# Second-batch routing in another order with TensorE filled, block 0 split by chunk, and the last block's product added to the MLP's input by a one-hot matmul

## The chip, the cores and the metric

One NeuronCore of a Trainium2 chip runs the whole program. The metric is the device time of one launch in microseconds (us). The kernel before takes 655.53 us, the median of three runs (655.28 to 655.53).

## The reference, cut to what matters

Sliding-window attention with four sink keys (2 batches, 8 heads, 768 tokens, width 64) feeds a mixture of experts with one expert per token, and that feeds a two-layer MLP. All of it is float32.

```python
x = attn_out.transpose(0, 2, 1, 3).reshape(1536, 512)
xn = x / (norm(x) + 1e-6); en = emb / (norm(emb) + 1e-6)
logits = xn @ en.T / tau                    # 8 experts
expert_idx = argmax(logits, 1); gate_w = softmax(logits)[expert_idx]
for e in range(8):                          # w1[e]: 512x1024, w2[e]: 1024x512
    out[mask_e] = gate_w * (relu(x[mask_e] @ w1[e]) @ w2[e])
h = out @ w_in                              # 512x2048
return maximum(0.01 * h, h) @ w_out         # 2048x512
```

## The kernel before, in words

The program has three stages, and each engine has its own instruction stream, written out by hand and tied together by semaphores. There is no planner.

**Attention** works through 48 units (8 head pairs by 6 query tiles of 128 tokens). A unit's four groups of work are scores (L763), masking and row maximum on VectorE (L1150), the exponential on ScalarE (L569), and transposes and the product with the values on TensorE (L776, L803, L804, L813). Two units make a group, of which there are 24; `group_out` on VectorE divides by the row sums (L1165 to L1173) and writes the tokens to `xc`, which SyncE stores to DRAM (`x_tokens`). The values carry extra columns, so that the router's logits come out of the same product (L1180).

**Routing** turns the logits of 1536 tokens into a list of token numbers by expert. Each expert has 13 slots of 128 places (104 slots). The first batch's 768 tokens are routed while the second batch's attention runs. The second batch is routed at the end of attention (`second_batch`): four tiles of tokens are EARLY and two are LATE. VectorE finds each token's expert (`choose`, L1226 to L1238), TensorE counts ranks with triangular and all-one matrices (L819, L821, L828), VectorE works out slot and place (`placed`, L1288 to L1301), makes one-hot rows (`in_places` L1307, `in_rows` L1313), and TensorE multiplies these to a list (`listed`, L836, float32), which VectorE adds to the first batch's (`ids`, L1348). Interleaved with it, `table` counts the blocks of each expert, and `slots_of_blocks` lists the slot of each block.

**The experts** run in 16 blocks of 128 tokens here. GpSimd gathers a block's rows with an indirect DMA (`x_blk`, L492). TensorE transposes them (L954). Every operand of the large products is split into a high part (ScalarE, rounded to float32r) and a low part (VectorE, the remainder), and a product is three matmuls (L959 hi·hi, L960 and L961 with one low part each). A block is 24 matmuls for the hidden layer, whose transposes go through L983, and 24 for the output. In the first block of each expert ScalarE and VectorE also split the weights of the next expert, in 16 chunks (L637, L1495), while SyncE loads those of the one after (`raw`, L306, L310). The block's result is copied out of PSUM (`y_sb`, L684) and GpSimd scatters it to `y_tokens` in DRAM with an indirect DMA (L498).

**The MLP** runs over three tiles of 512 tokens, each in 16 steps `f`: `mlp_hidden` (12 matmuls), then on ScalarE and VectorE the leaky maximum and the split (L708, L1557, L711, L1559), and `mlp_out` (12 matmuls). Its input is loaded from `y_tokens` by 4 column chunks (`y_in`, L374), transposed (L1017) and split (L697, L1545).

Between the stages stand two handovers. Attention to experts: last group, second routing, gather of block 0, its transposes, its high part as one instruction, its low part as one instruction, first matmul. Experts to MLP: the last block's `y_sb`, its scatter, the wait for that scatter on SyncE (`y_stored`), the loads of `y_in`, transposes, splits, first matmul; TensorE runs 64 filler transposes of the identity there (`keep_busy`, L854), and `w_out`'s first piece is loaded ahead of `y_in`.

## Time and profile before

| what | value |
|---|---|
| median of three runs | 655.53 us |
| profiled execution, its own time | 656.51 us |
| its span, first to last instruction | 654.8 us |
| TensorE busy | 614.4 us |
| granted TensorE clock, mean | 0.987 |

The profiled execution lies 0.98 us above the median of the runs, and 1.7 us of it lie outside the span. A row of a timeline reads: start, duration (both us), engine, line, operation, output and inputs, shape, count, and in brackets how long the engine had been idle and what released it. The clock is given as a share of 2.4 GHz, so 0.50 is the level of 1.2 GHz. A float32r matmul of 512 columns lasts 0.39 us, but a new one starts every 0.23 us.

### The profile page before, as it was taken

Reading aid. Unit: us, or ns where it says so; the run is one execution under the profiler, and the core shown is the slowest. Engines: PE = TensorE matmul, PEld = TensorE weight load, DVE = VectorE, ACT = ScalarE, POOL = GpSimd, SP = SyncE. Lnnn points to the kernel's source line nnn. Section 1 sums busy time; section 2 is a strip of 40 time slices with the busy share of each in tenths; the row PEclk is TensorE's granted clock in tenths of the full one; section 3 lists DMA queues with packets and bytes.
Section 4 is the critical chain, followed back from the end, with each engine's and each line's share of the span. In section 5 each row is a group of like instructions: output and inputs, shape, how many; then the busy total and the mean of one; then the engine's idle time right before and its main releaser. Section 6 shows DMA issues by size and latency. Waiting matters only on the chain.

```text
span 654.8 us, 10705 instructions
## 1 busy us (share of the span) xinstructions
PE 614.4 (94%) x3158; PEld 494.1 (75%) x3159; DVE 313.1 (48%) x858; ACT 288.3 (44%) x591; POOL 77.8 (12%) x185
## 2 busy tenths in 40 slices
PE   1999988993999999999999989999999999999997
PEld 1877666772778878877878868888878888788886
DVE  3567688785781263759144743333422222522222
ACT  1566665770583274768354843333322222422222
POOL 4000010000322222232232300000000000000000
PEclk9999999996899999999999999999999999999999
DMA  6156666532395145839526391000120000100001
GB/s 254 54 210 216 208 200 207 180 99 92 101 345 180 40 145 200 269 134 351 175 95 241 111 298 26 1 0 1 52 77 0 0 0 0 64 0 0 0 0 64
DMA packets 38114, 76.78 MB, mean 117 GB/s; under 512 B 2936, under 2 KB 15224, under 8 KB 37568
## 3 DMA queue, kind: packets, MB, share of 16 engines
q1 hardware_dynamic: 34992, 66.32, 29.5%
q0 software_dynamic: 2800, 9.18, 4.1%
q10 hardware_dynamic: 288, 0.88, 0.4%
q8 instruction: 15, 0.25, 0.2%
q14 instruction: 19, 0.16, 0.1%
HBM read 65.36 MB, written 11.01 MB: 117 GB/s over the span
## 4 chain that ended last, share of the span: by engine, by line
PE 50%; issue 24%; POOLq 8%; DVE 8%; DMA 5%; POOL 2%; DVEq 2%; ACT 1%; SPq 0%; ACTq 0%
PE bank L959 13%; PE bank L961 13%; PE bank L960 13%; PE bank L763 3%; DMA v_flat<-in_v 2%; POOLq L515 2%; PE bank L776 2%; DVE p_sb L1150 2%; PE bank L744 2%; PE bank L804 1%; PE bank L803 1%; POOLq L503 1%; DMA tau_f<-in_tau 1%; POOLq L506 1%; POOLq L512 1%
## 5 line engine op out<-in xcount | busy, mean ns | idle before, releaser
L1557 DVE TENSOR_TENSOR g_sb<-g_sb,bank 128x512 f32<-128x512 f32 x48 | 33.0, 688 | 139.7 <-ACT g_sb L708 139.7
L708 ACT ACTIVATE g_sb<-bank 128x512 f32<-128x512 f32 x48 | 28.7, 598 | 145.7 <-PE bank L961 145.6
L959 PE MATMUL bank<-hiB,gT_hi 128*128 128x512 f32 x192 | 75.3, 392 | 0.5 <-DVE gT_lo L1559 0.2
L959 PE MATMUL bank<-yT_hi,hiA 128*128 128x512 f32 x192 | 75.6, 394 | 0.1
L960 PE MATMUL bank<-yT_lo,hiA 128*128 128x512 f32 x192 | 74.8, 389 | 0.0
L961 PE MATMUL bank<-hiB,gT_lo 128*128 128x512 f32 x192 | 74.8, 389 | 0.0
L960 PE MATMUL bank<-loB,gT_hi 128*128 128x512 f32 x192 | 74.7, 389 | 0.0
L961 PE MATMUL bank<-yT_hi,loA 128*128 128x512 f32 x192 | 74.7, 389 | 0.0
L1495 DVE TENSOR_TENSOR loB<-raw,hiB 128x512 fp32r<-128x512 f32 x80 | 51.2, 687 | 23.4 <-ACT hiB L637 23.3
L637 ACT ACTIVATE hiB<-raw 128x512 fp32r<-128x512 f32 x80 | 45.2, 621 | 11.3 <-issue 11.3
L569 ACT ACTIVATE p_sb<-p_sb,nmax 128x288 f32<-128x288 f32 (+1 forms) x96 | 43.9, 507 | 13.6 <-DVE nmax L1150 13.2
L1559 DVE TENSOR_TENSOR gT_lo<-g_sb,gT_hi 128x512 fp32r<-128x512 f32 x48 | 33.2, 692 | 33.5 <-ACT gT_hi L711 33.5
L1495 DVE TENSOR_TENSOR loA<-raw,hiA 128x512 fp32r<-128x512 f32 x64 | 40.1, 688 | 16.1 <-ACT hiA L637 13.7
L1150 DVE CUSTOM_DVE_ANT_0 p_sb<-bank,mask 128x288 f32<-128x288 f32 (+1 forms) x96 | 37.5, 428 | 21.4 <-PE bank L763 17.4
L763 PE MATMUL bank<-k_sb,q_sb 64*128 64x288 f32 (+1 forms) x192 | 35.1, 443 | 13.5 <-issue 12.0
L581 ACT ACTIVATE pT<-bank 128x256 f32<-128x256 f32 (+1 forms) x96 | 33.4, 387 | 32.5 <-PE bank L776 32.0
L711 ACT ACTIVATE gT_hi<-g_sb 128x512 fp32r<-128x512 f32 x48 | 30.3, 632 | 36.2 <-DVE g_sb L1557 36.2
L1504 DVE TENSOR_TENSOR hT_lo<-bank,hT_hi 128x512 fp32r<-128x512 f32 x32 | 22.1, 690 | 47.2 <-ACT hT_hi L670 41.0
L959 PEld LDWEIGHTS bank<-hiB,gT_hi 128*128 128x128 f32 x192 | 36.0, 188 | 9.5 <-DVE gT_lo L1559 2.2
L959 PEld LDWEIGHTS bank<-yT_hi,hiA 128*128 128x128 f32 x192 | 36.1, 188 | 8.6 <-DVE yT_lo L1545 1.4
L961 PEld LDWEIGHTS bank<-yT_hi,loA 128*128 128x128 f32 x192 | 36.0, 188 | 7.6
L961 PEld LDWEIGHTS bank<-hiB,gT_lo 128*128 128x128 f32 x192 | 36.0, 188 | 7.5
(211 smaller groups left out, 1187.6 us busy)
## 6 DMA issues: line engine op xcount, KB each, us to landing
raw<-in_w SPq DMA_DIRECT2D x32, 1024.0 KB, 6.3
v_flat<-in_v SPq DMA_DIRECT2D x8, 584.0 KB, 8.0
raw<-in_w_in SPq DMA_DIRECT2D x4, 1024.0 KB, 5.3
raw<-in_w_out SPq DMA_DIRECT2D x4, 1024.0 KB, 8.9
vT_sb<-in_vT SPq DMA_DIRECT2D x8, 448.0 KB, 6.7
k_sb<-in_kT SPq DMA_DIRECT2D x7, 480.0 KB, 4.4
x_tokens<-xc SPq DMA_DIRECT2D x24, 128.0 KB, 1.9
y_in<-y_tokens SPq DMA_DIRECT2D x12, 256.0 KB, 4.2
```

Of the source, the lines that this page charges most:

```text
L569: act.activation(p, p, ACT.Exp, bias=nmax[:, 2 * (u % 2) + h:2 * (u % 2) + h + 1], scale=-1.0).then_inc(exp_done, 1)
L581: act.activation(pT[2 * (u % 2) + h][:, at], pT_ps[h][:, at], ACT.Copy).then_inc(pT_done, 1)
L637: act.activation(hi_w[:, j * WCH:(j + 1) * WCH], raw[:, j * WCH:(j + 1) * WCH], ACT.Copy).then_inc(whi_done, 1)
L711: act.activation(gT_hi[f % 2][:, :], g_sb[f % 2][:, :], ACT.Copy).then_inc(ghi_done, 1)
L763: pe.matmul(s_ps[2 * (u % 2) + h][:, 0:w], q_sb[n % 2][rows, i * P:(i + 1) * P], k_sb[n % 2][rows, c:c + w], start=True, stop=True).then_i ...
L959: pe.matmul(ps, lhs_hi, rhs_hi, start=first_, stop=False)
L960: pe.matmul(ps, lhs_hi, rhs_lo, start=False, stop=False)
L961: return pe.matmul(ps, lhs_lo, rhs_hi, start=False, stop=last_)
L1150: dve.tensor_tensor_reduce(p_sb[:, g % 2, at, 0:w], s_ps[at][:, 0:w], m[:, 0:w], -SCALE, 3.0e38, ALU.add, ALU.min, nmax[:, at:at + 1]).the ...
L1495: dve.tensor_tensor(lo_w[:, at], raw[:, at], hi_w[:, at].bitcast(F32), ALU.subtract).then_inc(signal, 1)
L1557: dve.tensor_tensor(g_sb[f % 2][:, :], g_sb[f % 2][:, :], g_ps[f % 2][:, :], ALU.max).then_inc(leaky_done, 1)
L1559: dve.tensor_tensor(gT_lo[f % 2][:, :], g_sb[f % 2][:, :], gT_hi[f % 2][:, :].bitcast(F32), ALU.subtract).then_inc(glo_done, 1)
```

## The change

Five parts, in the order in which they run.

1. **Routing.** `choose` has four steps in place of five (comparison and priority are one instruction per tile, and the differences `z` come later). `region` is gone, as the expert's first row is now part of the rank sums. Four of the early one-hot places are made by ScalarE (`early_places`, four Square and four Relu instructions), and the rows of all EARLY tiles are one VectorE instruction with broadcasts. The list product takes float32r operands. The last group's tokens are written by ScalarE (`last_tokens`). The table's steps 1 to 4 move ahead of `ids`, and the last squares and `slots_of_blocks` move ahead of block 0's low part.
2. **Fillers.** TensorE runs 6, 14, 8, 8, 36 and 4 filler transposes between the steps of routing and after block 0's transposes.
3. **Block 0.** Its four chunks of 128 columns go through transposes, high part and low part one by one, into four PSUM banks, and `hidden` waits per chunk.
4. **Last block.** VectorE works out, once, which rows of the first 512 tokens the last block holds (`last_block`, 6 steps, ahead of its expert loop). Those rows' scatter is sent to unused rows. SyncE stores zeros to the first 512 rows of `y_tokens` at the start, loads `y_in` when the scatter before the last has landed, then `w_out`'s pieces 0 to 2, and piece 3 after the last scatter. TensorE transposes `y_in` into four PSUM banks and adds `y_sb` times a one-hot matrix to each, a float32 matmul of 512 columns per chunk (`last_added`).
5. **MLP.** The 64 fillers go. The first tile's `mlp_hidden(0, 0)` moves out of the loop and later ones to the end of the loop's body. The second batch's gates (`gate_exp(1)`, `inverse_norms(1)`, `gates(1)`) move into the first tile's steps 4, 2 and 6. ScalarE waits for the last scatter after the splits of `y_in`.

```diff
+            for t in range(TB // P):
+                sp.dma_start(y_tokens[t * P:(t + 1) * P, :], zeros[:, :]).then_inc(pads_stored, 16)
...
-            load_w_out(0)
-
             total = sp.value_load(itab[0:1, 2 * E:2 * E + 1], min_val=E, max_val=MAXB)
-            sp.wait_ge(y_stored, total * 16 + DMA_AHEAD)
+            sp.wait_ge(y_stored, total * 16 + DMA_AHEAD - 16)
...
-            for piece in range(1, 4):
+            for piece in range(3):
                 load_w_out(piece)
+            sp.wait_ge(split_done[3], 4 * E + AHEAD)
+            sp.wait_ge(y_stored, total * 16 + DMA_AHEAD)
+            src = w_out[12 * P:16 * P, :].rearrange("(c p) f -> p c f", p=P)
+            sp.dma_start(raw[:, 3 * 2048:4 * 2048].rearrange("p (c f) -> p c f", c=4), src).then_inc(raw_in[3], 16)
...
+            def last_tokens():
+
+                g = GROUPS - 1
+                o, r, xs = o_at(g), rden[:, g % 2, :], xc[:, g % XR, :, :]
+                act.wait_ge(evicted, g + 1 + O_AHEAD)
+                act.wait_ge(x_stored[g % XR], 16 * (g // XR) + DMA_AHEAD)
+                for j in range(4):
+                    mm = act.activation(xs[:, j // 2, j % 2 * D:(j % 2 + 1) * D], o[:, j, 0:D], ACT.Copy, scale=r[:, j:j + 1])
+                mm.then_inc(x_done, 1)
+
+            def early_places():
+
+                act.wait_ge(early_slots, 1)
+                for i in range(EARLY.stop):
+                    act.activation(gmask[:, i * P:(i + 1) * P], number[:, :], ACT.Square, scale=-1.0, bias=slot[:, 1, i:i + 1])
+                act.drain()
+                for i in range(EARLY.stop):
+                    act.activation(in_place[:, i, :], gmask[:, i * P:(i + 1) * P], ACT.Relu, scale=back[:, i:i + 1],
+                                   bias=away[:, i:i + 1]).then_inc(early_placed, 1)
...
-            act.wait_ge(xtr_done, 1)
-            act.activation(xT_hi[:, :, :], xT_ps[:, :].rearrange("p (c t) -> p c t", c=CD), ACT.Copy).then_inc(xhi_done, 1)
+            for c in range(CD):
+                act.wait_ge(xtr0_done, c + 1)
+                act.activation(xT_hi[:, c, :], xT0_ps[c], ACT.Copy).then_inc(xhi_done, 1)
...
-            def listed(tiles, first_, last_, placed_before=None):
-
-                for i in range(tiles.start, tiles.stop):
-                    if placed_before is not None:
-                        pe.wait_ge(placed_done, placed_before + i - tiles.start + 1)
-                    mm = pe.matmul(list_ps, in_place[:, i, :], in_row[:, i, :],
-                                   start=(first_ and i == tiles.start), stop=(last_ and i == tiles.stop - 1))
-                return mm
+            def listed(i):
+
+                return pe.matmul(list_ps, in_place[:, i, :], in_row[:, i, :], start=(i == 0), stop=(i == QT - 1))
...
+                keep_busy(6, pT_ps[0])
                 pe.wait_ge(oh_done, 2)
                 ranks_seen(rank_ps)
                 ranks(rank_ps, EARLY, True).then_inc(rank_done, 1)
                 for j in range(EARLY.stop):
                     pe.matmul(late_ps.rearrange("p (i e) -> p i e", e=E)[:, EARLY.stop:, :], ones[:, :],
                               onehot_b[:, j:j + 1, :].to_broadcast([P, QT + 1 - EARLY.stop, E]), start=False, stop=False)
+                keep_busy(14, pT_ps[0])
                 pe.wait_ge(oh_done, 3)
                 ranks(late_ps, LATE, True).then_inc(rank_done, 1)
-                listed(EARLY, True, False, 2 * QT + EARLY.stop)
-                listed(LATE, False, True, 2 * QT + QT + EARLY.stop).then_inc(rows_done, 1)
+                keep_busy(8, pT_ps[0])
+                pe.wait_ge(placed_done, 10)
+                for i in range(EARLY.stop):
+                    pe.wait_ge(early_placed, i + 1)
+                    listed(i)
+                keep_busy(8, pT_ps[0])
+                for i in range(LATE.start, QT):
+                    pe.wait_ge(placed_done, 12 + i - LATE.start)
+                    mm = listed(i)
+                mm.then_inc(rows_done, 1)
+                keep_busy(36, pT_ps[0])
...
+            def first_x_transposed():
+
+                pe.wait_ge(x_done, GROUPS)
+                pe.wait_ge(gathered, 16)
+                for c in range(CD):
+                    pe.transpose(xT0_ps[c], x_blk[:, c * P:(c + 1) * P], ident[:, :]).then_inc(xtr0_done, 1)
+
...
+                                if j == 0:
+                                    pe.wait_ge(xlo_done, k * CD + c + 1)
...
+            def last_added(c):
+
+                pe.matmul(yT0_ps[c][:, :], y_sb[:, c * P:(c + 1) * P], last_at[:, :], start=False, stop=True).then_inc(ytr_done, 1)
+
+            def first_y_transposed(c):
+
+                pe.wait_ge(y_in_done[c], 16)
+                for t in range(TB // P):
+                    pe.matmul(yT0_ps[c][:, t * P:(t + 1) * P], y_in[:, t, c * P:(c + 1) * P], ident[:, :],
+                              is_transpose=True, start=(t == 0), stop=False)
+
...
-            keep_busy(64, bank[6])
             total = pe.value_load(itab[0:1, 2 * E:2 * E + 1], min_val=E, max_val=MAXB)
+            pe.wait_ge(xlo_done, total * CD + CD)
+            first_y_transposed(0)
+            first_y_transposed(1)
+            pe.wait_ge(last_done, 1)
             pe.wait_ge(yev_done, total + 1)
-            pe.wait_ge(xlo_done, total + 1)
-            y_transposed(0, (0, 1))
+            last_added(0)
+            last_added(1)
+            for c in (2, 3):
+                first_y_transposed(c)
+                last_added(c)
             for piece in range(4):
-                pe.wait_ge(split_done[piece], 4 * E + AHEAD)
+                pe.wait_ge(split_done[piece], 4 * E + AHEAD - 2 * (piece == 3))
+            mlp_hidden(0, 0)
...
+            def last_denominators():
+
+                g = GROUPS - 1
+                dve.wait_ge(pv_done, 4 * g + 4 + AHEAD)
+                dve.wait_ge(pvs_done, sink_groups(g) + 1)
+                at = o_at(g)[:, :, D:D + 1].rearrange("p t c -> p (t c)")
+                dve.tensor_scalar(rden[:, g % 2, :], at, 1e-9, None, ALU.add)
...
             def in_places(tiles):
-                for i in tiles:
-                    dve.tensor_scalar(in_place[:, i, :], number[:, :], slot[:, 1, i:i + 1], None,
-                                      ALU.is_equal).then_inc(placed_done, 1)
+                for i in range(tiles.start, tiles.stop):
+                    dve.tensor_scalar(in_place[:, i, :], number[:, :], slot[:, 1, i:i + 1], away[:, i:i + 1],
+                                      ALU.is_equal, ALU.mult).then_inc(placed_done, 1)
             def in_rows(tiles):
-                for i in tiles:
-                    dve.tensor_scalar(in_row[:, i, :], number[:, 0:SLOTS], slot[:, 0, i:i + 1], away[:, i:i + 1],
-                                      ALU.is_equal, ALU.mult).then_inc(placed_done, 1)
-
-            def second_batch(last_group):
-
-                early, late = range(EARLY.start, EARLY.stop), range(LATE.start, LATE.stop)
+                width = [P, tiles.stop - tiles.start, SLOTS]
+                dve.tensor_tensor(in_row[:, tiles, :], number[:, 0:SLOTS].unsqueeze(1).to_broadcast(width),
+                                  slot[:, 0, tiles].unsqueeze(2).to_broadcast(width), ALU.is_equal).then_inc(placed_done, 1)
+
+            def second_batch(grouped):
+
+                g = GROUPS - 1
                 logit_sums(EARLY)
-                for step in range(5):
+                for step in range(2):
                     dve.drain()
                     choose(step, EARLY)
-                last_group()
+                if grouped:
+                    last_denominators()
+                dve.drain()
+                if grouped:
+                    dve.reciprocal(rden[:, g % 2, :], rden[:, g % 2, :])
+                choose(2, EARLY)
+                dve.drain()
+                if grouped:
+                    logits(o_at(g), rden[:, g % 2, :], g % 3, HP - 1)
+                choose(3, EARLY)
                 logit_sums(LATE)
+                dve.drain()
+                choose(0, LATE)
+                dve.drain()
+                choose(1, LATE)
                 dve.wait_ge(rank_done, 2)
-                for step in range(5):
-                    dve.drain()
-                    choose(step, LATE)
-                    placed(step, 1, EARLY, rank_ps)
-                in_places(early)
+                placed(0, 1, EARLY, rank_ps)
+                dve.drain()
+                choose(2, LATE)
+                placed(1, 1, EARLY, rank_ps)
+                dve.drain()
+                choose(3, LATE)
+                placed(2, 1, EARLY, rank_ps)
+                dve.drain()
+                placed(3, 1, EARLY, rank_ps)
+                dve.tensor_tensor(back[:, EARLY], token[:, QT:QT + EARLY.stop], slot[:, 1, EARLY], ALU.subtract)
+                dve.drain().then_inc(early_slots, 1)
+                in_rows(EARLY)
                 dve.wait_ge(rank_done, 3)
-                for step in range(4):
-                    placed(step, 1, LATE, late_ps)
-                    if step == 0:
-                        table(0)
-                    else:
-                        in_rows(early[step - 1:step])
-                    dve.drain()
-                placed(4, 1, LATE, late_ps)
-                in_rows(early[3:])
-                in_places(late)
-                dve.drain()
-                in_rows(late)
-                for step in range(1, 3):
-                    table(step)
-                    dve.drain()
+                placed(0, 1, LATE, late_ps)
+                table(0)
+                dve.drain()
+                placed(1, 1, LATE, late_ps)
+                table(1)
+                dve.drain()
+                placed(2, 1, LATE, late_ps)
+                table(2)
+                dve.drain()
+                placed(3, 1, LATE, late_ps)
+                in_rows(LATE)
+                dve.drain()
+                in_places(LATE)
+                table(3)
+                dve.drain()
+                table(4)
                 dve.wait_ge(rows_done, 2)
-                dve.tensor_tensor(ids[:, :], list_ps, list_0[:, :], ALU.add).then_inc(ids_done, 1)
-                for step in range(3, 7):
+                dve.tensor_tensor(ids[:, :], list_0[:, :], list_ps, ALU.subtract).then_inc(ids_done, 1)
+                dve.drain()
+                for step in range(5, 7):
                     table(step)
                     dve.drain()
                 dve.drain().then_inc(table_done, 1)
+                differences()
+                if grouped:
+                    dve.wait_ge(x_done, GROUPS)
+                    for last in (GROUPS - 2, GROUPS - 1):
+                        squares(xc[:, last % XR, :, :], last % 3, HP - 1)
+                square_sums()
+                for step in range(5):
+                    slots_of_blocks(step)
+                    dve.drain()
+                dve.drain().then_inc(slots_done, 1)
...
+            def last_block(step):
+
+                sel, ids_f, moved = in_last, ids_f32, moved_by
+                if step == 0:
+                    dve.tensor_scalar(last_slot[:, :], nblk[:, E - 1:E], 1.0, float((E - 1) * ROWS - 1), ALU.mult, ALU.add)
+                    dve.tensor_copy(ids_f, ids[:, :])
+                elif step == 1:
+                    dve.tensor_scalar(sel, number[:, 0:SLOTS], last_slot[:, 0:1], None, ALU.is_equal)
+                    dve.tensor_scalar(moved, ids_f, float(TB), float(N), ALU.is_lt, ALU.mult)
+                elif step == 2:
+                    dve.tensor_tensor(moved, moved, sel, ALU.mult)
+                    dve.tensor_tensor(sel, sel, ids_f, ALU.mult)
+                elif step == 3:
+                    dve.tensor_reduce(last_id[:, :], sel, AX_X, ALU.add)
+                    dve.tensor_tensor(out_ids[:, :], ids_f, moved, ALU.add)
+                elif step == 4:
+                    dve.tensor_scalar(last_ids[:, :], number[:, 0:TB // P], -float(P), last_id[:, 0:1], ALU.mult, ALU.add)
+                else:
+                    for t in range(TB // P):
+                        dve.tensor_scalar(last_at[:, t * P:(t + 1) * P], number[:, :], last_ids[:, t:t + 1], None, ALU.is_equal)
+
...
-            x_low(0)
-            for step in range(5):
-                slots_of_blocks(step)
-                dve.drain()
-            dve.drain().then_inc(slots_done, 1)
-            for g in (GROUPS - 2, GROUPS - 1):
-                squares(xc[:, g % XR, :, :], g % 3, HP - 1)
-            square_sums()
+            for c in range(CD):
+                dve.wait_ge(xhi_done, c + 1)
+                dve.tensor_tensor(xT_lo[:, c, :], xT0_ps[c], xT_hi[:, c, :].bitcast(F32), ALU.subtract).then_inc(xlo_done, 1)
+            for step in range(6):
+                last_block(step)
+                dve.drain()
+            dve.drain().then_inc(last_done, 1)
```

## Rows read from the trace of the kernel before

**Rows 1.** Windows at both handovers: window, length, busy (count) by engine, clock, DMA share, GB/s:
```profile
150.00:155.00 5.00, 2.22 (x11) 1.96 (x11) 4.37 (x28) 0.00 (x0) 0.00 (x0) 0.81 0.75 237
165.00:170.00 5.00, 5.00 (x13) 3.84 (x13) 2.49 (x8) 0.05 (x1) 2.15 (x4) 0.50 0.06 9
...
376.00:378.00 2.00, 2.00 (x21) 2.00 (x19) 0.36 (x2) 0.76 (x6) 0.00 (x0) 1.00 0.32 121
```

**Rows 2.** Timeline of the second batch's routing, 144 to 157 us:
```profile
146.00 0.62 DVE L1213 TENSOR_REDUCE lg<-lg_all 128x32 f32<-128x256 f32 x1
147.09 0.66 PE L813 MATMUL bank<-v_flat,pT 128*128 128x292 f32 x2
148.65 0.42 DVE L1173 TENSOR_TENSOR xc<-bank,rden 128x256 f32<-128x256 f32 x1
...
151.43 0.87 DVE L1307 TENSOR_SCALAR in_place<-number,slot 128x128 f32<-128x128 f32 x4
155.04 0.58 DVE L1313 TENSOR_SCALAR in_row<-number,slot,away 128x104 f32<-128x104 f32 x2
156.65 0.27 DVE L1348 TENSOR_TENSOR ids<-bank,list 128x104 int32<-128x104 f32 x1 [0.54 <-PE bank L836]
```

**Rows 3.** Timeline of block 0's gather, transposes and splits, 157 to 165 us:
```profile
157.20 1.08 POOL L492 DMA_INDIRECT x_blk<-x_tokens,ids  x1 [11.98 <-DVE ids L1348]
161.57 1.09 PE L954 MATMUL bank<-ident,x_blk 128*128 128x128 f32 x4 [4.96 <-DMA x_blk<-x_tokens,ids]
163.32 0.69 DVE L1499 TENSOR_TENSOR xT_lo<-bank,xT_hi 128x512 fp32r<-128x512 f32 x1 [5.36 <-ACT xT_hi L642]
163.93 0.38 DVE L1272 TENSOR_TENSOR later<-number,kbase 128x224 f32<-128x224 f32 x1
164.16 0.79 PE L959 MATMUL bank<-hiA,xT_hi 128*128 128x512 f32 x1 [1.51 <-DVE xT_lo L1499]
```

**Rows 4.** Timeline of block 0 and block 1's start, 167 to 181 us:
```profile
167.98 0.18 DVE L1218 TENSOR_REDUCE ss<-ss_all 128x6 f32<-128x24 f32 x1
169.95 0.63 ACT L637 ACTIVATE hiB<-raw 128x512 fp32r<-128x512 f32 x1 [6.66 <-issue]
170.25 0.39 PE L961 MATMUL bank<-hiA,xT_lo 128*128 128x512 f32 x1
174.26 0.47 PE L959 MATMUL bank<-hiA,hT_hi 128*128 128x512 f32 x1 [0.64 <-DVE hT_lo L1504]
180.39 0.39 PE L959 MATMUL bank<-hiB,xT_hi 128*128 128x512 f32 x1
```

**Rows 5.** Timeline of the handover to the MLP, 361 to 390 us:
```profile
361.81 1.52 POOL L498 DMA_INDIRECT y_tokens<-y_sb,dcopy  x1 [0.82 <-issue]
368.34 6.19 DVE L1495 TENSOR_TENSOR loA<-raw,hiA 128x512 fp32r<-128x512 f32 x10
371.81 7.15 PE L854 MATMUL bank<-ident 128*128 128x128 f32 x64
372.08 0.60 ACT L684 ACTIVATE y_sb<-bank 128x512 f32<-128x512 f32 x1 [0.23 <-PE bank L961]
374.21 1.21 POOL L498 DMA_INDIRECT y_tokens<-y_sb,dcopy  x1 [0.93 <-issue]
377.18 2.04 SPq L374 DMA_DIRECT2D y_in<-y_tokens  x4
383.25 0.47 PE L959 MATMUL bank<-yT_hi,hiA 128*128 128x512 f32 x1
389.89 0.50 PE L959 MATMUL bank<-hiB,gT_hi 128*128 128x512 f32 x1 [0.16 <-DVE gT_lo L1559]
```

**Rows 6.** DMA issues, 140 to 185 us: KB each, median us to landing:
```profile
y_tokens<-y_sb,dcopy POOLq DMA_INDIRECT x1, 7.5
```

**Rows 7.** Timeline of SyncE's queue, 0 to 24 us, around the store of zeros:
```profile
8.09 0.56 SPq L322 DMA_DIRECT2D x_tokens<-zeros  x1
...
19.85 0.33 SPq L293 DMA_DIRECT2D vT_sb<-in_vT  x1
```

171 lines of the change are left out of this document (96 added, 75 removed).

## The prediction

> **What bounds the kernel now.** I read the page's busy table and its 40 slices first: TensorE is busy almost everywhere, and the only slices with a low granted clock are the two between attention and the experts. Then the windows around both handovers, then the timeline of each. The reader is to see two holes. The first runs from the last product with the values, which ends at 147.75 (147.09 + 0.66) [rows 2], to the first expert matmul at 164.16 [rows 3]: 16.4 us in which VectorE, a gather and a chain of two splits set the pace, while TensorE's granted clock falls to 0.50 [rows 1]. The second runs from 371.8, when the last expert matmul hands over, to the MLP's first matmul at 383.25 and its first `mlp_out` at 389.89 [rows 5]. Everything between and behind the holes is TensorE's own stream: 24 matmuls and 4 transposes take 6.13 us from 174.26 to 180.39 [rows 4]; a transpose takes 0.112 (7.15 / 64) [rows 5], so a matmul takes 0.237. A block of 48 matmuls and 12 transposes is then 12.7 us. The change touches both holes and leaves the stream as it is, so I sum the two holes.
>
> **Routing up to the token list.** Before, from the first logit sum at 146.00 to the end of `ids` at 156.92 are 10.9 us [rows 2]. Gone from VectorE's chain: four one-hot places, 0.87; the last group's tokens, 0.42 and a gap of 0.1; the step that multiplies by the priority and the one that adds the region, about 0.26 each with their drains and partly twice, together 0.7; the four early rows, 0.33 each for the shape of the pair that takes 0.58 [rows 2], which were spread over steps and cost about 0.9 of the chain; the wait for the list, 0.54. That is 3.5. Added: the early rows as one instruction of 416 columns, which lies between 0.38 (224 columns) and 0.69 (512 columns) [rows 3], I take 0.59; the two late rows about as before; comparison per tile instead of at once, 0.4; a wait of some 0.3, because the remade chain asks for the last group's denominators before TensorE has finished at 147.75; two table steps ahead of `ids`, 0.4. That is 1.7. `ids` should end 1.8 us earlier, at 155.1. ScalarE's eight instructions for the early places must not be later than VectorE's late places; no such shape stands in the rows, so between 0.1 and 0.6 each, and with 0.17 in a row they are ready about 153, a microsecond ahead of need. At 0.6 each they would cost 2.5. ScalarE has nothing else to do there. The fillers stand in TensorE's order ahead of the list's products: 8 of them are 0.9, and I see 0 to 0.5 of it late.
>
> **Gather and block 0.** The gather keeps its 4.4 us from 157.20 to 161.57 [rows 3]; issued 0.28 behind `ids`, as before, at 155.4, it lands at 159.8. Before, four transposes at 0.50, one high part and one low part (0.69) took 2.6 us to the first matmul at 164.16 [rows 3]. By chunks the first pair is one transpose, a 128-column copy and a subtraction, some 0.9. But VectorE now runs the squares and `slots_of_blocks` first: 4 instructions of about 0.45, the sum, and five steps that begin with the one of 0.38 [rows 3], 4.5 us from the table's end at 155.9, so it is free at 160.5, just in time. And TensorE must enter its loop: ScalarE took 1.8 us from the end of the sum at 168.16 to its first instruction in the loop at 169.95, released by nothing but issue [rows 4]. TensorE's entry counts from the gather, and no row shows it alone: it is under 2.6 (161.57 to 164.16), and I take 1.5. So the first matmul comes at about 161.3: 2.9 us earlier (2 to 3.5).
>
> Block 0 took 16.23 (164.16 to 180.39), which is 12.7, and 2.8 for 14 starts at the low clock (6.09 from 164.16 to 170.25 [rows 3, 4], less 14 times 0.237), and 0.64 of waiting for `hT_lo` [rows 4]. With fillers from 147.8 on the clock stays, and the 2.8 go. Against it, VectorE does `last_block` between block 0's low part and its loop: 13 instructions of 0.16 to 0.25 and six drains, 3.0 us, then a loop entry of up to 1.8. It reaches the weights' low parts at 166, and needs 4 of them (0.62 each, 6.19 / 10 [rows 5]) and `h_low` before TensorE can go on: 169.4, where TensorE arrives at 167.7. So the wait grows from 0.64 to 1.8. Block 0 is 12.7 + 1.8 = 14.5, and block 1 starts at 175.8, against 180.39. **Gain at the first handover: 4.6 us** (2.9 + 2.8 - 1.1), between 2.5 and 6.5: without VectorE's lateness 6, with a chain of routing that gains nothing 2.8.
>
> **Experts to MLP.** The scatter of block 14 is issued at 361.81 [rows 5] and lands some 3 to 7.5 us later [rows 6], so SyncE loads `y_in` at 365 to 369 and it is there at 371 instead of after 377.18 + 3. TensorE does the 8 transposes of chunks 0 and 1 from 371.9 to 372.8 in place of fillers; `y_sb` ends at 372.68 (372.08 + 0.60). Then come four joins. A float32 product of 292 columns shows 0.66 [rows 2]; less the 0.16 by which a matmul's duration exceeds its pace (0.39 - 0.237), and scaled to 512 columns, it is 0.88. The bounds are 0.24 (a float32r one) and 1.16 (0.66 scaled whole). With the eight other transposes (0.9) between them, 372.8 + 3.5 + 0.9 gives the first MLP matmul at 377.2. Chunk 0's high and low part (0.6 + 0.69) are ready at 375.1, long before. `mlp_hidden` 0 and 1 take 2.84 each, to 382.9; the leaky maximum and split of step 0 take four instructions of 0.6 to 0.69 from 380.1 to 382.9. So `mlp_out` starts at 383.2 instead of 389.89: 6.7. I take 0.2 off for semaphores. **Gain at the second handover: 6.5 us** (4 to 7.3). ScalarE must have the last scatter (issued 374.21 + 1.21) and `w_out`'s first piece before step 0. The first takes 3 us in the quiet, to 377.2, and 7.5 beside weight loads [rows 5, 6]. `w_out` 1 waits for VectorE's seventh and eighth low part, at 369.6, and `w_out` 2 for the twelfth, at 372.2 (pace of 368.34, 6.19 x10 [rows 5]); about 3 us per 1 MB, so they are nearly through when the scatter starts. I take the quiet end; ScalarE is free at 378.0.
>
> **The rest at nothing.** The gates' six small exponentials go into a step where ScalarE works 1.8 us of 5.5; without that cover they would cost 1.9. The zeros for `y_tokens` are four more issues of 0.56 behind 8.09, and SyncE's next is at 19.85 [rows 7]; if their 1 MB got into the way of loads or code, up to 0.5. The changed waits in the expert loop sit ahead of matmuls that queue already.
>
> **Sum.** 4.6 + 6.5 = 11.1. From the profiled execution's own 656.51 that leaves 645.4; this execution was 0.98 above the median of 655.53, so against the median the forecast is **644.4 us**.
>
> **Rivals.**
> A. *The fillers don't hold the clock.* All 88 ahead of block 0 are transposes or sparse. Then the 2.8 of block 0 are paid again, and up to 0.5 in the list and transposes: 644.4 + 3.3 = 647.7. For it: the clock fell with TensorE at 2.22 of 5 us [rows 1], so a moderate load is no guarantee. Against it: 64 fillers in a row for 7.15 us ran at 1.00, and at 376 to 378 us nothing but fillers ran [rows 1, 5]. The Trainium skill ("TensorE: Matmul & The Clock Gate", Part 4, PE-mode transpose) says that the full clock does not engage for transposes, since they don't count as busy in the same way; by it the time would be this rival's. The trace disagrees as far as holding goes. Chance 0.10.
> B. *The last scatter or `w_out` comes late.* SyncE now puts `y_in` ahead of `w_out`, and the scatter may share the queues with two pieces. At 7.5 us it lands at 381.7, ScalarE starts `hiB` and step 0 at 382.3 instead of 380.1, and with it `mlp_out`: 2.2 to 4 lost, 647.5. For it: [rows 6]. Against it: the pieces' timing above. Chance 0.17.
> C. *Slower: the streams lose their pace.* The expert loop's chunk waits (3 more in each of 16 blocks) and the MLP loop's moved branch break TensorE's queue. It would need 11.1 / 16 = 0.7 us per block to reach zero, 0.23 per wait; at 1 us per block it gives 660. Nothing speaks for it: the 6.13 us up to 180.39 hold no gap although block 1's loop entry and branch lie in them [rows 4]. Chance 0.07, of which 0.04 beyond no change and 0.03 around it.
> D. *The join does nothing.* `y_in` waits for the scatter after all, or the joins cost 1.16 and are late: the second gain is 1 to 2, 649.5. Chance 0.05.
> E. *Both holes shrink more*: VectorE isn't late in block 0 and the entry is short, 641.8. Chance 0.12.
> The forecast itself, 642.8 to 646.5, has 0.49.
>
> **How the numbers follow.** The range from 641.3 to 648.8 takes in E in most, A and B, and leaves out C, D and joint mishaps. Within 0.2% (1.3 us) is about what a measurement of this kernel can't tell from no change. Slower by more has 0.04 and the same 0.03, both from C; faster 0.93.
>
> **What would show it.** Right: granted clock 1.00 in every window up to 175 us; `ids` at 155; first expert matmul at 161 to 161.5; a wait of VectorE's making before the first `hT` matmul; `y_in` issued before 370; four joins of 0.9; first `mlp_out` 11 us earlier in the span. Wrong: a clock of 0.50 after 153; the list's products behind fillers; `hiB` or `g_sb` of step 0 released by the scatter; matmul pace in the stream other than 0.237.

## The result and the profile after

| | before | after |
|---|---|---|
| device time, median | 655.4 us (654.54 to 655.53, 4 runs) | **650.56 us** (650.19 to 650.73, 4 runs) |
| ratio | | 0.9917, 95% interval 0.9899 to 0.9935 |
| profiled execution, own time (span) | 656.51 (654.8) | 650.19 (648.5) |
| mean granted clock | 0.987 | 0.992 |

The change is faster, by 4.8 us where 11.1 were forecast, and the median lies above the range. All comparisons use the fast executions; one of the ten of e1 below, at 1023.22 us and a mean clock of 0.562, was slow and is left out. The windows of the kernel after, cut at the first expert matmul, `y_sb` of block 0, the end of the expert matmuls, the first MLP matmul and the first `mlp_out` (columns as in [rows 1]):

```profile
147.00:164.33 17.33, 11.66 (x102) 9.99 (x102) 10.79 (x56) 4.84 (x17) 1.75 (x4) 0.97 0.30 88
164.33:179.95 15.62, 15.62 (x62) 12.56 (x63) 12.44 (x32) 9.95 (x20) 4.38 (x7) 0.81 0.39 113
179.95:368.07 188.12, 185.55 (x901) 152.66 (x899) 98.02 (x158) 109.19 (x202) 54.09 (x104) 1.00 0.57 199
368.07:373.38 5.31, 5.31 (x25) 3.04 (x24) 3.56 (x7) 3.57 (x7) 0.34 (x2) 1.00 1.03 385
373.38:381.94 8.56, 5.71 (x25) 4.40 (x24) 3.68 (x7) 3.12 (x6) 1.01 (x1) 1.00 0.57 197
```

The ledger of the two profiled spans, which lie 6.3 us apart (the profile before is 1.1 above its median, that after 0.4 below), the marks of before from [rows 2 to 5] and from its `y_sb` of block 0 at 180.67:

| stretch | before | after | difference | forecast |
|---|---|---|---|---|
| start to the last value product (147.09, 146.83) | 147.09 | 146.83 | -0.26 | 0 |
| to the first expert matmul | 17.07 | 17.50 | **+0.43** | -2.9 |
| to `y_sb` of block 0 | 16.51 | 15.62 | -0.89 | -1.7 |
| to the end of the expert matmuls | 191.14 | 188.12 | **-3.02** | 0 |
| to the first MLP matmul | 11.44 | 5.31 | -6.13 | } |
| to the first `mlp_out` | 6.64 | 8.56 | **+1.92** | } -6.5 |
| to the end | 264.91 | 266.56 | **+1.65** | 0 |

The first handover, where 4.6 us were expected, gives 0.7 with what lies ahead of it; 3.0 come from a place where nothing was changed on purpose; and of the 6.1 us that the join brings, 3.6 are given back behind it. The timeline of after at the first handover (start, duration, engine, line, operation, tiles; in brackets the idle time and what ended it):

```profile
151.04 1.28 ACT L624 ACTIVATE gmask<-number,slot 128x128 f32<-128x128 f32 x4 [1.73 <-DVEq L1434]
152.40 1.65 ACT L627 ACTIVATE in_place<-gmask,away,back 128x128 fp32r<-128x128 f32 x4
...
155.32 4.13 PE L896 MATMUL bank<-ident 128*128 128x128 f32 x36
155.53 0.26 DVE L1454 TENSOR_TENSOR ids<-list,bank 128x104 int32<-128x104 f32 x1 [1.08 <-PE bank L878]
...
160.75 0.18 DVE L1370 TENSOR_SCALAR slot_of<-slot_f 128x32 int32<-128x32 f32 x1
161.74 0.63 PE L1015 MATMUL bank<-ident,x_blk 128*128 128x128 f32 x4 [2.29 <-issue]
163.99 0.88 DVE L1649 TENSOR_TENSOR xT_lo<-bank,xT_hi 128x128 fp32r<-128x128 f32 x4 [3.06 <-issue]
164.33 0.80 PE L1019 MATMUL bank<-hiA,xT_hi 128*128 128x512 f32 x1 [1.52 <-DVE xT_lo L1649]
169.90 0.69 DVE L1635 TENSOR_TENSOR loB<-raw,hiB 128x512 fp32r<-128x512 f32 x1 [2.08 <-issue]
```

`ids` end at 155.79, 1.1 us earlier than in [rows 2]. Then the gain is gone: TensorE's last filler ends at 159.45 and VectorE's last table step at 160.93, and both then stand 2.3 and 3.1 us in "issue": the profile names nothing that they wait for, and the gather, issued at 156.08 with 3.4 us to landing, is there at 159.5. In the program they leave the banded branch (the If/Else around attention and routing) at this point. Branch instructions aren't in the trace, so that the time is the exit's is my reading. From TensorE's transposes to its first product pass another 2.6 us. Before, the same exits lay beside the wait for the gather [rows 3]. The second handover:

```profile
360.40 2.03 SPq L388 DMA_DIRECT2D y_in<-y_tokens  x4
363.92 1.00 POOL L510 DMA_INDIRECT x_blk<-x_tokens,gcopy  x1 [0.77 <-issue]
368.35 0.60 ACT L728 ACTIVATE y_sb<-bank 128x512 f32<-128x512 f32 x1
369.00 1.98 PE L1076 MATMUL bank<-last_at,y_sb 128*128 128x512 f32 x4
372.76 0.18 POOL L537 COPY dcopy<-out_ids 128x1 int32 x1 [7.34 <-issue]
373.38 0.47 PE L1019 MATMUL bank<-yT_hi,hiA 128*128 128x512 f32 x1
373.94 1.01 POOL L516 DMA_INDIRECT y_tokens<-y_sb,dcopy  x1 [0.83 <-issue]
378.55 0.63 ACT L680 ACTIVATE hiB<-raw 128x512 fp32r<-128x512 f32 x1 [4.33 <-DMA y_tokens<-y_sb,dcopy]
381.94 0.80 PE L1019 MATMUL bank<-hiB,gT_hi 128*128 128x512 f32 x1 [2.85 <-DVE gT_lo L1701]
```

The joins come on time. But GpSimd, which issued a gather that nobody needs at 363.92, can copy the last block's ids only at 372.76, and so the last scatter leaves 5.0 us after `y_sb` is there (368.95 to 373.94); ScalarE's first `hiB` waits for it. The kernel before issues the same idle gather, at 367.55, and it cost nothing there: it landed in 3.4 us. Here it goes beside the loads of `y_in` and `w_out` and takes 8.6.

### The profile page after: what moved, and what is told of

Its sections match the earlier page's. It is cut to its first block, busy times and chain, and to the rows that moved or that the text cites. A ratio compares the mean times of both kernels' runs of the same rounds, so it can differ in the third digit from the quotient of the medians.

```text
span 648.5 us, 10853 instructions
## 1 busy us (share of the span) xinstructions
PE 612.5 (94%) x3166; PEld 494.4 (76%) x3167; DVE 313.0 (48%) x865; ACT 292.1 (45%) x606; POOL 77.2 (12%) x185
## 4 chain that ended last, share of the span: by engine, by line
PE 52%; issue 24%; POOLq 9%; DVE 7%; DMA 3%; ACT 2%; DVEq 2%; POOL 1%; SPq 0%; ACTq 0%
PE bank L1019 13%; PE bank L1021 13%; PE bank L1020 13%; PE bank L808 3%; PE bank L821 2%; POOLq L536 2%; PE bank L789 2%; PE bank L848 2%; PE bank L849 2%; DVE p_sb L1232 1%; POOLq L521 1%; DMA v_flat<-in_v 1%; DMA tau_f<-in_tau 1%; POOLq L527 1%; PE bank L858 1%
## 5 line engine op out<-in xcount | busy, mean ns | idle before, releaser
L1232 DVE CUSTOM_DVE_ANT_0 p_sb<-bank,mask 128x288 f32<-128x288 f32 (+1 forms) x96 | 37.5, 428 | 21.6 <-PE bank L808 17.5
L1020 PEld LDWEIGHTS bank<-loB,gT_hi 128*128 128x128 f32 x192 | 36.5, 190 | 7.4
```

What stands on the lines that cost most here:

```text
L1020: pe.matmul(ps, lhs_hi, rhs_lo, start=False, stop=False)
L1232: dve.tensor_tensor_reduce(p_sb[:, g % 2, at, 0:w], s_ps[at][:, 0:w], m[:, 0:w], -SCALE, 3.0e38, ALU.add, ALU.min, nmax[:, at:at + 1]).the ...
```

## The experiments

All times are medians beside runs of the kernel before on the same chip. I call V the start of the last value product; it moves by up to 3 us from trace to trace, so stretches are counted from it.

### The streams: 3.0 us by addresses

Theory: `carry`, `gcopy` and `dcopy`, three tiles of 4 bytes a partition that take 96 with padding, are now declared ahead of `raw`, and everything behind them stands elsewhere in SBUF. **e1**, the kernel before with that alone:

```diff
+        carry = sb("carry", [P, 1], I32)
+        gcopy = sb("gcopy", [P, 1], I32)
+        dcopy = sb("dcopy", [P, 1], I32)
         raw = sb("raw", [P, NCH * WCH], F32)
...
-        carry = s2("carry", [P, 1], I32)
-        gcopy = s2("gcopy", [P, 1], I32)
-        dcopy = s2("dcopy", [P, 1], I32)
         xT_hi = s2("xT_hi", [P, CD, P], F32R)
```

> The kernel before, with only the declarations of carry, gcopy and dcopy (12 bytes, 96 with padding) moved ahead of raw, as the changed kernel has them. This moves raw, hiA, loA, hiB and loB by 96 bytes per partition and leaves xT_hi and hT_hi where they are. Theory M (memory phase): the 15 blocks from 1 to 15 took 191.4 us before and 188.4 after, because in the kernel before the stationary operands lie 96 bytes off the phase (address modulo 128) of the moving ones and after they lie in the same phase; a matmul then starts every 0.227 instead of 0.235 us. M expects a block of 12.28 instead of 12.53 us and the time 2.5 to 3.5 us below before. Rival W (waits): the shorter pace comes from the new chunk waits or the loop's code; W expects 12.53 and no change.

Measured: 652.69 against 656.03, ratio 0.9942 (0.9925 to 0.9958). A block takes 12.28 us as in the kernel after, where before had 12.53. `y_sb` of two blocks in before, in e1 and in after:

```profile
206.48 0.60 ACT L684 ACTIVATE y_sb<-bank 128x512 f32<-128x512 f32 x1 [4.41 <-PE bank L961]
219.01 0.60 ACT L684 ACTIVATE y_sb<-bank 128x512 f32<-128x512 f32 x1 [4.39 <-PE bank L961]
```

```profile
204.88 0.60 ACT L684 ACTIVATE y_sb<-bank 128x512 f32<-128x512 f32 x1 [4.29 <-PE bank L961]
217.16 0.60 ACT L684 ACTIVATE y_sb<-bank 128x512 f32<-128x512 f32 x1 [4.29 <-PE bank L961]
```

```profile
205.37 0.60 ACT L728 ACTIVATE y_sb<-bank 128x512 f32<-128x512 f32 x1 [4.29 <-PE bank L1021]
217.65 0.60 ACT L728 ACTIVATE y_sb<-bank 128x512 f32<-128x512 f32 x1 [4.29 <-PE bank L1021]
```

From `y_sb` of block 0 to that of the last block, before takes 191.4 us, e1 188.2 and after 188.4. So the whole 3.0 us is placement; the changed waits in the loop bring nothing and cost 0.2 at most. **e3** is the reverse, the kernel after with the three tiles declared between `loA` and `hiB`:

> The changed kernel with the three tiny tensors between loA and hiB: hiA and loA are back at 0 modulo 128, hiB and loB and the activations stay at 96. Theory M: blocks of the experts whose weights are in A (0, 2, 4, 6) run at a pace of 0.235 and take 12.53, those in B stay at 12.28; in the MLP mlp_hidden (stationary A, moving yT) slows to 0.235 and mlp_out (B) stays at 0.227; together 5 to 6 us more than the changed kernel. Rival A: the experts in A slow down as well, but mlp_hidden does not (its moving operand is yT). Rival W: nothing changes.

Measured 657.13 (one run), span 655.4: experts whose weights stand in `hiA`, `loA` take 12.54 a block (their distance to `xT` is 96 bytes off again), those in `hiB`, `loB` 12.28. That it is slower than even the kernel before comes from the MLP, whose hidden products also read `hiA` and `loA`: one of its 48 steps takes 5.57 us here and 5.44 in before and after, some 6 us in all. **e2**, **e5**, **e6** and **e15** leave the weights where the kernel before has them and shift `xT` and `hT`, with what stands behind them, by a spare tensor of 4 (32 with padding), 1952, 416 and 160 bytes. In the experts' products `xT` and `hT` are the stationary operands and the weights, 512 columns wide, the moving ones; the expectation of e2 has these names the wrong way round, which changes nothing about the distance.

```diff
         dcopy = s2("dcopy", [P, 1], I32)
+        spare = s2("spare", [P, WORDS], I32)
         xT_hi = s2("xT_hi", [P, CD, P], F32R)
```

> The kernel before with one more tiny tensor ahead of xT_hi, which moves xT_hi, xT_lo, hT_hi and hT_lo by 32 bytes to address 0 modulo 128, where the weights lie; the weights stay. Theory M (the phase of the two operands to each other counts): blocks of 12.28 us and 2.5 to 3.5 us less than before, as in the other run. Rival A (the absolute address of the moving operand counts, which must be 96 modulo 128): 12.53 us and no change. Rival W: no change.

> The kernel before, with a spare tensor of 1952 bytes a partition behind carry, gcopy and dcopy, so that xT, hT and what follows in that region stand a whole 2048 bytes further than without the three tiny ones; raw and the four weight buffers stay where the kernel before has them. Theory M' (the pace of the streams hangs on the distance between the stationary and the moving operand's addresses; a distance of 0 modulo 2048 is fast): blocks of 12.28 us as in the kernel after and a pace of 0.227 us a matmul, fifteen blocks in 188.3, span about 651.5. Rival (the absolute place of the weights or of raw counts, which only moved in the kernel after and in e1): blocks stay at 12.50 to 12.53, span about 654.8.

> The same with a spare tensor of 416 bytes: the distance between the weight buffers and xT is then 512 modulo 2048, where e2 had 128 (blocks 12.50) and e5 has 0. If the distance counts modulo 512 or less: blocks of 12.28. If it counts modulo 1024 or 2048: 12.50. If the distance counts not at all: 12.50 here and in e5.

> The kernel before with a spare tensor of 160 bytes: the distance from the weight buffers to xT and hT is 256 modulo 512 (e2 had 128 and 12.50 us a block, e5 and e6 had 0 and 512 and 12.28). Blocks of 12.28: the distance counts modulo 256. Blocks of 12.50: it counts modulo 512.

| | before | e2 | e15 | e6 | e5 |
|---|---|---|---|---|---|
| distance of `xT_hi` from `hiA`, bytes a partition, modulo 2048 | 96 | 128 | 256 | 512 | 0 |
| us a block | 12.53 | 12.50 | 12.30 | 12.29 | 12.28 |
| time (e5, e6, e15 one run) / before beside it | 655.4 | 655.08 / 656.03 | 654.57 / 656.43 | 653.71 / 656.48 | 654.4 / 656.48 |

e2 was a miss: it tested that both operands should have one phase modulo 128, and moved nothing (ratio 0.9997, 0.998 to 1.0015). The others agree with a **distance that is a multiple of 256 bytes**. The blocks show this; single times scatter by as much as the effect.

### The second handover: the idle gather and the loads beside it

**e4**: the kernel after, without the last block's gather.

```diff
+            total = pool.value_load(itab[0:1, 2 * E:2 * E + 1], min_val=E, max_val=MAXB)
...
-                        gather_block(k + 2)
+                        with pool.If(k < total - 1):
+                            gather_block(k + 2)
                         scatter_block(k)
...
-            dve.wait_ge(gathered, total * 16 + 32)
+            dve.wait_ge(gathered, total * 16 + 16)
```

> The changed kernel, in which GpSimd does not gather in the last block (that gather fetches rows no block uses). Theory G: the last scatter was late (issued 373.94, 5 us after y_sb) because GpSimd's copy of the place numbers waits for the gather issued at 363.92, which took 8.6 us to land beside y_in and w_out; so ScalarE waited for the scatter until 378.55, mlp_out came at 381.94 and TensorE's clock fell. G expects the scatter about 1.5 us after y_sb ends, its landing before 376, no wait of ScalarE over 1 us, mlp_out of step 0 about 11 us after the last expert matmul instead of 13.9, granted clock 1.00 there, and 3 to 5 us less than the changed kernel (646 to 647.5). Rival S (SyncE's loads alone delay the scatter's own transfer): the scatter is issued early but lands after 377 all the same, and the time stays within 1 us of the changed kernel.

Measured 646.70, ratio 0.9867 (0.9839 to 0.9895), 3.9 us under the kernel after. In the traces 3.0 of it lie behind the last `y_sb`, and the rest ahead of V, where nothing was changed:

```profile
361.31 0.45 POOL L537 COPY dcopy<-out_ids 128x1 int32 x1 [0.30 <-issue]
367.56 0.60 ACT L730 ACTIVATE y_sb<-bank 128x512 f32<-128x512 f32 x1
369.69 1.22 POOL L516 DMA_INDIRECT y_tokens<-y_sb,dcopy  x1 [0.83 <-issue]
376.24 0.63 ACT L682 ACTIVATE hiB<-raw 128x512 fp32r<-128x512 f32 x1 [2.81 <-DMA y_tokens<-y_sb,dcopy]
379.63 0.50 PE L1021 MATMUL bank<-hiB,gT_hi 128*128 128x512 f32 x1 [1.36 <-DVE gT_lo L1703]
```

The scatter now leaves 1.5 us behind `y_sb` instead of 5.0, TensorE's stall is 1.4 instead of 2.9, and from `mlp_out` to the end it is 265.07 instead of 266.56: the clock, at 0.50 from 382 to 385 in the kernel after, doesn't fall. But the scatter's landing still takes 6.3 us. **e12** is e4 with two of the three loads of `w_out` taken away from beside it:

```diff
             load_y(0)
-            for piece in range(3):
-                load_w_out(piece)
+            load_w_out(0)
             sp.wait_ge(split_done[3], 4 * E + AHEAD)
             sp.wait_ge(y_stored, total * 16 + DMA_AHEAD)
+            load_w_out(1)
+            load_w_out(2)
```

> e4 with pieces 1 and 2 of w_out held back until the last scatter has landed, so that only y_in and piece 0 (1 MB) are under way beside it. Theory S (beside the loads the last scatter needs 6.3 us from issue to landing, where a quiet one needs about 4): it lands in 4.0 to 4.8 us, ScalarE's first hiB starts at 374.2 to 374.8 instead of 376.24, which leaves the hidden layer's end as the limit, mlp_out at 378.0 to 378.6 instead of 379.63: span 643.4 to 644.2 (e4 644.7), if the held pieces are not late at f = 4 (each needs 3 to 4 us alone). Rival (the 6.3 us are the scatter's own): hiB at 376.2 as before, and the held pieces come later: span 644.7 to 647.

```profile
368.55 0.60 ACT L731 ACTIVATE y_sb<-bank 128x512 f32<-128x512 f32 x1
374.31 0.62 ACT L683 ACTIVATE hiB<-raw 128x512 fp32r<-128x512 f32 x1
379.38 0.50 PE L1022 MATMUL bank<-hiB,gT_hi 128*128 128x512 f32 x1 [0.16 <-DVE gT_lo L1704]
```

From the last `y_sb` to the first `mlp_out`: after 13.59, e4 12.07, e12 10.83, and `hiB` waits for nothing. The last scatter landed in 3.0 us. The time (646.15, one run, span 644.5) shows little of it, since this execution reached its last `y_sb` 0.7 us later from V than e4; e14 below has both, and 10.88 for the same stretch.

### The first handover: branch exits, fillers, and VectorE

**e7** puts the last squares behind block 0's low parts; **e8** also takes the 36 fillers out of the branch and puts 24 behind its exit.

```diff
-                differences()
-                if grouped:
-                    dve.wait_ge(x_done, GROUPS)
-                    for last in (GROUPS - 2, GROUPS - 1):
-                        squares(xc[:, last % XR, :, :], last % 3, HP - 1)
-                square_sums()
                 for step in range(5):
                     slots_of_blocks(step)
...
+            differences()
+            dve.wait_ge(x_done, GROUPS)
+            for last in (GROUPS - 2, GROUPS - 1):
+                squares(xc[:, last % XR, :, :], last % 3, HP - 1)
+            square_sums()
             for step in range(6):
                 last_block(step)
```

```diff
                 mm.then_inc(rows_done, 1)
-                keep_busy(36, pT_ps[0])
...
             pe.wait_ge(w0lo_done, NCH)
+            keep_busy(24, pT_ps[0])
```

> The kernel after, with VectorE's last squares of routing (156.5 to 159.0 in its trace, 2.3 us) moved behind the low part of block 0's transposed rows, so that VectorE leaves the branch sooner. Theory X (leaving the branch costs VectorE 3.1 us, and that sets the first expert matmul): slots_of_blocks ends near 158.5, VectorE is free at 161.6 instead of 163.8; TensorE's transposes stay at 161.7 (its own exit), low parts from about 162.6, first matmul 163.0 to 163.3 instead of 164.33, 1.0 to 1.3 us less, and with a shorter idle stretch perhaps up to 1 us less of low clock in block 0: median 648.5 to 649.6 (kernel after 650.56). Rival (the 3.1 us are the wait for the transposes, not the exit): first matmul at 164.3 whatever stands ahead, median 650.5.

> As e7, and with the 36 fillers at the end of TensorE's routing taken out of the branch and 24 put behind its exit instead. Theory X: TensorE leaves the branch at 155.3 + 2.3 = 157.6, its 24 fillers run to 160.4, the gather has landed by about 160.5 (4.4 us after its start at 156.1, as in the kernel before), so the transposes stand at 160.5 to 160.8, VectorE (free at 161.6) is late, first matmul 162.0 to 162.4, 2 us earlier than in the kernel after, and the idle stretches are under 1.5 us: if fillers hold the granted clock when no gap stands between them and the first matmul, block 0's first matmuls run at 0.23 and not 0.43, a further 0.9 to 2.5 us: median 646.3 to 647.8. If fillers do not hold it (rival A of the prediction), only the 2 us come: 648.5, with the clock at 0.50 again from 163 on.

Measured: e7 651.17 (ratio 0.9908, 0.9877 to 0.9939), e8 650.70 (0.9923, 0.9894 to 0.9952): neither differs from the kernel after. e7 missed in time and in place: its first matmul came at V + 18.3 (after: 17.5), although VectorE had left the branch in time:

```profile
161.83 0.63 PE L1015 MATMUL bank<-ident,x_blk 128*128 128x128 f32 x4 [1.88 <-issue]
162.48 0.88 DVE L1643 TENSOR_TENSOR xT_lo<-bank,xT_hi 128x128 fp32r<-128x128 f32 x4 [4.04 <-ACT xT_hi L686]
164.09 0.79 PE L1019 MATMUL bank<-hiA,xT_hi 128*128 128x512 f32 x1 [1.19 <-DVE xT_lo L1643]
```

The profile names VectorE's low parts, but those of all four chunks are ready at 163.36, and TensorE starts only at 164.09, 2.26 us behind its transposes. Between the two it enters its loop. The same interval is 2.27 in e12 and 2.28 in e13, where VectorE was early as well. By that interval TensorE could not have started before 164.0 in the kernel after either, 0.3 us ahead of its 164.33. In e8 the place was right, with the first matmul at 161.72. Its windows, then its timeline:

```profile
160.46:161.30 0.84, 0.84 (x5) 0.84 (x5) 0.07 (x1) 0.38 (x2) 0.00 (x0) 0.50 0.03 10
...
161.72:162.50 0.78, 0.78 (x6) 0.65 (x5) 0.70 (x5) 0.12 (x1) 0.27 (x2) 1.00 0.00 0
```

```profile
167.47 0.66 PE L1046 MATMUL bank<-ident,h_sb 128*128 128x128 f32 x4 [1.38 <-ACT h_sb L710]
173.00 0.47 PE L1019 MATMUL bank<-hiA,hT_hi 128*128 128x512 f32 x1 [3.03 <-DVE hT_lo L1638]
```

TensorE's first filler behind the exit starts 1.01 us after the end of the list, so without fillers inside the branch its exit takes no more than that. The 24 fillers hide its way into the loop too: the first product follows the transposes by 1.26 us. They start at the low clock and run at it for 6 us (155.3 to 161.3), then the clock rises ahead of the first real product, and block 0's first stream runs at 0.23 a matmul instead of 0.43. And then TensorE waits 1.4 us for ScalarE (which waits for the moved squares) and 3.0 for VectorE (which comes from `last_block`). `y_sb` of block 0 is at V + 34.8, even later than after's 33.1. **What the clock gives, VectorE takes**: in the kernel after, the low clock had hidden its lateness.

**e9** removes all fillers of the second batch and those ahead of block 0 (the `keep_busy` calls with 6, 14, 8, 8, 36, 4).

> The kernel after without the fillers of TensorE in the second batch's routing (6, 14, 8, 8 and 36) and without the 4 and 4 ahead of the first expert matmul. Theory F (fillers keep the granted clock up over routing, and what they bring ends at the branch exits, since the clock falls there anyway): the clock is at 0.50 for part of 147 to 157, the small matmuls of the list take 0.2 to 1.0 us more together, block 0's first matmuls run at 0.43 as in the kernel after; first expert matmul within 1 us of 164.3, median 650.0 to 651.5 (kernel after 650.56). If the fillers carried a large part of the first handover's gain (the prediction's 2.8 us by the clock), the median is 652.5 to 653.5. Rival: the fillers delay the products queued behind them (in e7 and e8 eight of them ran at half the clock between the two halves of the list, 1.5 to 1.9 us), and without them ids are ready earlier: first matmul at 163.3, median 649.5.

```profile
153.92 0.26 DVE L1448 TENSOR_TENSOR ids<-list,bank 128x104 int32<-128x104 f32 x1 [0.57 <-PE bank L878]
157.99 1.09 PE L1010 MATMUL bank<-ident,x_blk 128*128 128x128 f32 x4 [4.10 <-DMA x_blk<-x_tokens,ids]
162.37 0.88 DVE L1643 TENSOR_TENSOR xT_lo<-bank,xT_hi 128x128 fp32r<-128x128 f32 x4 [3.03 <-issue]
162.71 0.79 PE L1014 MATMUL bank<-hiA,xT_hi 128*128 128x512 f32 x1 [3.64 <-DVE xT_lo L1643]
```

Measured 648.38, ratio 0.9875 (0.9839 to 0.9911): without a filler it is not slower, rather faster than the kernel after (the intervals overlap; in the traces `ids` are 0.5 and `y_sb` of block 0 is 1.05 us earlier from V). The rival was right about `ids`. With fillers the start of `ids` comes at V + 8.70 when the clock stays up (after, e4) and at V + 9.82 when it falls (e7, e8, and e12 with the very routing of e4), because the eight fillers ahead of the late list then take 2.0 us instead of 1.1. What decides which, I don't know. The 3.03 us of VectorE stand here too, with TensorE already waiting: **here VectorE's exit sets the first matmul**, where in e7 and e12 TensorE's own way did, and in the kernel after the two end 0.3 us apart. Shortening one alone brings little.

**e10** joins e4, e8's fillers, and the squares in VectorE's wait ahead of `ids`; **e11** also moves `last_block` to GpSimd.

```diff
-                dve.wait_ge(rows_done, 2)
...
                     for last in (GROUPS - 2, GROUPS - 1):
                         squares(xc[:, last % XR, :, :], last % 3, HP - 1)
                 square_sums()
+                differences()
+                dve.wait_ge(rows_done, 2)
...
```

For e11 the six steps of `last_block` leave VectorE, and behind GpSimd's `norms(1)` stand the same operations, the last column read by its index instead of summed (cut at the marks):

```diff
-            for step in range(6):
-                last_block(step)
-                dve.drain()
...
+            pool.tensor_scalar(in_last, numbers[:, 0:SLOTS], last_slot, None, ALU.is_equal)
+            pool.tensor_scalar(moved_by, ids_f32, float(TB), float(N), ALU.is_lt, ALU.mult)
...
+            pool.tensor_copy(out_ids[:, :], moved_by)
+            for t in range(TB // P):
+                pool.tensor_scalar(last_at[:, t * P:(t + 1) * P], numbers, last_ids[:, t:t + 1], None, ALU.is_equal)
```

> Three edits of the kernel after together: e4's (the last block issues no gather ahead of the last scatter), e8's place of the fillers (24 behind TensorE's branch exit, none of the 36 inside), and the last squares moved into VectorE's wait ahead of ids (2.2 us wide in e8's trace), so that ScalarE's loop doesn't wait for them as in e7 and e8. Theory X: first expert matmul at 161.5 to 162.0 at full clock; VectorE enters its loop 2.5 us sooner than in e8 (no squares between the low parts and last_block), its first four low weights end near 169.8 and hT_lo of block 0 near 170.4 instead of 172.2; block 0's wait for it falls from 3.0 to about 0.6 us and that for h_sb (1.4 us) goes: y_sb of block 0 at 176.5 to 177.2 (kernel after 179.95, e8 179.29). With e4's 3.8 us: median 643.0 to 644.5. Rival (block 0 is bound by the weights' split on ScalarE and VectorE, whichever comes first): y_sb of block 0 stays at 179, median 646.

> e10 and besides last_block (the twelve small operations that VectorE does between block 0's low parts and its loop, 3.9 us in the kernel after) moved to GpSimd, which is idle from 166 to 180 us. Theory: VectorE enters its loop at about 164.2 instead of 167.2, loB follows hiB at once, and hT_lo of block 0 waits for ScalarE alone (hT_hi at about 168.5): y_sb of block 0 0.4 to 1.0 us earlier than in e10, median 0.4 to 1.0 us under e10's. Rival: GpSimd needs more than 12 us for it, or shares VectorE's port, so that the first scatter or VectorE's split is late: same as e10 or up to 1 us more.

Measured: e10 645.98, ratio 0.9844 (0.9809 to 0.9879); e11 650.68, ratio 0.9915 (0.9888 to 0.9943). First of e10, then of e11:

```profile
162.23 0.50 PE L1021 MATMUL bank<-hiA,xT_hi 128*128 128x512 f32 x1 [0.21 <-DVE xT_lo L1651]
170.84 0.47 PE L1021 MATMUL bank<-hiA,hT_hi 128*128 128x512 f32 x1 [1.94 <-DVE hT_lo L1646]
177.13 0.60 ACT L730 ACTIVATE y_sb<-bank 128x512 f32<-128x512 f32 x1
```

```profile
162.67 0.50 PE L1037 MATMUL bank<-hiA,xT_hi 128*128 128x512 f32 x1
169.62 0.47 PE L1037 MATMUL bank<-hiA,hT_hi 128*128 128x512 f32 x1 [0.28 <-DVE hT_lo L1641]
172.43 5.44 POOL L564 TENSOR_SCALAR last_at<-kept 128x128 f32<-128x128 f32 x4
175.91 0.60 ACT L746 ACTIVATE y_sb<-bank 128x512 f32<-128x512 f32 x1
188.57 1.11 PE L1025 MATMUL bank<-ident,x_blk 128*128 128x128 f32 x4 [6.87 <-DMA x_blk<-x_tokens,gcopy]
```

Both have block 0 at full clock. It takes 14.90 us with `last_block` on VectorE and 13.24 without, and the difference, 1.66, is the difference of the two waits. On GpSimd the four `last_at` take 1.36 each (0.22 on VectorE), the gather of block 2 is late, and TensorE waits 6.9 us for it in block 1. **e13** mends that, and adds e12's hold, no filler ahead of `ids` and 12 instead of 24 behind the exit; **e14** is e13 with `last_block` on VectorE and e10's loop.

```diff
+            gather_block(2)
             for t in range(TB // P):
                 pool.tensor_scalar(last_at[:, t * P:(t + 1) * P], numbers, last_ids[:, t:t + 1], None, ALU.is_equal)
...
-                        with pool.If(k < total - 1):
-                            gather_block(k + 2)
                         scatter_block(k)
+                        with pool.If(k < total - 2):
+                            gather_block(k + 3)
```

> e11 mended: GpSimd issues the gather of block 2 ahead of the four last_at operations (5.4 us there), and in the loop each scatter is followed by the gather of three blocks on; besides, e12's hold of w_out's pieces, no filler ahead of ids, and 12 fillers behind the branch exit instead of 24. Theory: block 0 takes 13.2 us from its first matmul to y_sb as in e11 (e10 14.9, kernel after 15.6), block 1 follows after 13.15 and is not late, since the gather starts near 172.5 and is wanted near 181; first scatter about 4 us later than in e10 but ahead of y_sb of block 1; last expert matmul to mlp_out 11.1 as in e12. Against e10 (span 643.0): 1.9 us in block 0, 1.2 from the hold, 0.3 to 0.8 from the fillers: span 639.0 to 640.0, median 641 to 642.5 (where e10 had 645.98). Rival: the late first scatter holds y_sb of block 1 up, 0.5 to 2 us: 642 to 644.

> The same as e13 with last_block left on VectorE, as in e10. Tells what moving it is worth when GpSimd isn't late: block 0 14.9 us from first matmul to y_sb, 1.7 to 1.9 us more than e13, span 641 to 641.5. If block 0 is as fast as in e13, last_block on VectorE costs nothing, and the prediction's step on VectorE's late entry into its loop was wrong for another reason.

Measured: e13 647.35, ratio 0.9865 (0.9845 to 0.9885); **e14 644.46, ratio 0.9821 (0.9796 to 0.9845)**, the fastest version here, below both kernels. e13 has block 0 in 13.20 us again, but GpSimd, busy until 180.7 and 3.1 us at its loop's entry, sends the first scatter 4.6 us later than e14 (185.91 for 181.30), the gather behind it at 192.19, and block 2 waits 3.7 us and then starts at the low clock (17.37 us for this block):

```profile
199.63 0.69 PE L1023 MATMUL bank<-ident,x_blk 128*128 128x128 f32 x2 [3.73 <-DMA x_blk<-x_tokens,gcopy]
```

The expectation that its gather would be in time fell, and the rival's lateness came dearer than I had priced it. In e14 the low clock was back in block 0 (15.32 us), so e10 against e11 is the clean pair for `last_block`, not these two. Without fillers the list is ready sooner, and the squares ahead of `ids` are no longer hidden: `ids` start at V + 10.1 in e13 and e14 and at V + 8.18 in e9, which leaves up to 1.9 us there.

## Why the prediction was wrong, point by point

- **`ids` 1.8 us earlier: 1.1.** ScalarE's eight instructions for the early places take 0.32 and 0.41 each, inside my bounds of 0.1 to 0.6 but not at my 0.17, and two dependent rounds of them end at 154.05, not at 153. TensorE waits for them [1.36], and eight fillers and the late list come behind. I had put ScalarE ahead of need.
- **First expert matmul at 161.3: 164.33.** This is the first of the two steps that failed with weight. I gave VectorE "free at 160.5, just in time", and its work did end at 160.93. What I left out is its exit from the branch, 3.06 us. On TensorE I put the exit at nothing, and it stood 2.3 us behind its last filler, 2.2 beyond the gather's landing; and for the loop's entry I took 1.5, where e7, e12 and e13 show 2.3. Either path alone leads to 164. They were invisible before because they lay beside the gather's wait; e9 shows VectorE's 3.03 by itself, with the gather long landed. From the gather's start to the first transpose e9 takes 3.5 and not 4.4 us.
- **The clock stays with fillers: no.** In the kernel after it is 1.00 through the routing and falls to 0.70 at 163 and 0.50 at 164, with TensorE idle from 159.45 to 161.74 and from 162.8 to 164.33. So rival A's outcome came, the 2.6 us of slow starts (13 matmuls at 0.43 and not 0.227). That fillers are the wrong kind of work isn't the reason: in e8, e10 and e11 TensorE had nothing but fillers and the four transposes ahead of block 0, and in each the clock rose from 0.50 to 1.00 during them. The idle time is an obvious suspect, but no run shows it as the cause: with waits of 2.3 and 1.5 us, as in after, it fell, and with 1.54 and 1.20 us in e12 it stayed at 1.00; and in e13 and e14 TensorE has the same work and nearly the same waits up to block 0, where one finds 1.00 and the other 0.50. So what decides stays open. The Trainium skill ("TensorE: Matmul & The Clock Gate", Part 4, PE-mode transpose) says that the full clock doesn't engage for transposes; by that rule e8's first real product would have found 0.50, and the trace disagrees: it found 1.00.
- **VectorE late in block 0, wait 1.8, block 14.5.** In the kernel after this hardly shows (15.62 us, clock-bound). Once the clock held it came as forecast: 1.94 and 14.90 in e10. The two costs don't add: the low clock hides VectorE's lateness. I had counted on the clock being there, and so on the wait; in the kernel after it is the other way round.
- **Streams unchanged at 0.237: no.** -3.0 us, from the three small tiles' place (e1). The edit moves their declarations; I read it as bookkeeping. The 0.237 was too high besides: a block takes 12.53 us before and not 12.7.
- **Join 0.88 each, first MLP matmul 5.4 after the last expert's: right.** 0.86 and 5.31. `y_in` was issued at 360.4, earlier than my 365.
- **Last scatter at the quiet end: no.** This is the second. I took ScalarE free at 378.0; it started at 378.55, on a timeline where everything else was 3.8 us earlier (373.38 for 377.2). Rival B had the place and the effect but only the transfer as its cause. Two things are shown: GpSimd held by the gather nobody needs (e4, 3.0 us in the traces, half of it from the clock that fell in the stall) and the loads beside the scatter (e12 in one run, 1.2 us, and e14 again).
- **The zeros, up to 0.5.** The first matmul came 0.93 us later in after (12.95 for 12.02), and by V nothing is left of it.

In sum: first handover 4.6 forecast and 0.7 measured up to block 0's end, second 6.5 and 4.2 less 1.65 of clock, addresses 0 and 3.0. Each handover fell 3.9 us short. That the total came nearer is luck: the 3.0 us of the addresses stand in no term of the forecast.

## What to carry to other kernels

When a wait is shortened, ask what else lay beside it on every engine: here the ways out of a branch and into a loop, 2 to 3 us each, had cost nothing as long as the gather took longer. At the end of a software pipeline, look for the transfer that is issued only by habit: on an engine that works in order it holds up the one that matters. And keep a diff of declarations in view: compare block times far from the edit first, before explaining anything near it.

## What the hardware showed that I had not expected

- Where stationary and moving operand stood 0, 256 or 512 bytes apart in the partition (modulo 2048), one float32r matmul of 128x512 followed the other at about 0.228 us; at 96 and 128 bytes it was about 0.233: 12.28 to 12.30 against 12.50 to 12.54 us a block of 48 matmuls and 12 transposes. The five distances and the two weight buffers of e3 agree; why, no run shows.
- Where VectorE leaves the If/Else it stands idle for 3.0 to 3.1 us (after, e9), and TensorE for 1.5 to 2.4 with 36 fillers ahead of the exit (after, e4, e7, e12) but 1.0 at most without them (e8). At the entry of the expert loop VectorE stands 2.1 (after, e9) and GpSimd 2.5 to 3.1 (e11, e13), and TensorE's first product comes 2.3 behind its transposes (e7, e12, e13).
- GpSimd's copy behind an indirect gather started when that gather had landed: 7.34 us of "issue" in after (363.92 plus 8.6 is 372.5), 0.30 in e4 without it. A `drain` stands ahead of the copy, and no run tells which of the two waits.
- The same instructions can meet either clock: e4 and e12 share their routing, and the clock fell at 163 us in one and at 153 in the other.
